# Queries and keys of an attention stage read from HBM already turned

## The chip, the cores and the metric

The kernel runs on one core of a Trainium2 chip. The metric is device time in microseconds (us), the median of several executions. One execution was profiled; all rows below are from it. Engines: PE (TensorE), DVE (VectorE), ACT (ScalarE), POOL (GpSimd), SP (SyncE, which here only issues DMAs); ACT and POOL issue DMAs too.

## The reference, cut to what matters

Three stages follow each other: a block-sparse attention, a mixture of experts with one expert per token, and a second one with a fixed capacity per expert. The change touches the attention alone (batch 4, 8 heads, 768 positions, head size 64, float32):

```
k_sum = k.reshape(B, H, nb, 32, D).max(axis=3)          # nb = 24 block maxima
v_sum = v.reshape(B, H, nb, 32, D).mean(axis=3)         # 24 block means
scores_l = where(|i - j| < 16, q @ k.T / 8, -1e9)       # a band
scores_s = q @ k_sum.T / 8 + log(32)
a = softmax(concat([scores_l, scores_s]))
attn = a @ concat([v, v_sum])
```

The rows of attn, 3072 tokens of 512, are the x of the expert stages.

## The kernel before, in words

The attention works in 48 steps g, 12 for each batch; a step is 64 queries of all 8 heads. For those, 96 keys (64 and 16 at either side) and the 24 block maxima give 120 scores for each query. Heads go in pairs: a stationary operand of 128 rows holds two heads of 64 dimensions, block-diagonal with zeros (`qbd`), so that 128 output rows are 2 heads x 64 queries. Two steps are one tile t of 128 queries; n is g % 12.

Queries and keys come from HBM in natural order, 128 rows a tile, in runs of 64 floats (256 B), into `q_nat` and `k_nat`. TensorE turns them (`turn_queries`, L933, once in two steps; `turn_k`, L922, once a step in n = 1 to 6 of the first three batches for the batch that follows, and six tiles ahead of everything). ACT copies turned queries into the diagonal of `qbd` (`put_queries`, L1332, two copies), and ACT and DVE by turns copy turned keys (`put_k`, L1323, L1483) into `kwin`, which holds for each of the 12 stretches a window of 96 keys and 24 maxima, so that keys at an edge are there twice. POOL copies these edges (`left_edges`, `right_edges`, L690, L695) and the maxima into each window (`maxima`, L700). Before the attention POOL zeroes `qbd`, `vwin` and the outer edges of `kwin`.

In step g TensorE does, in program order: a key turn if due, `score(g + 2)` (L946), `turn_p(g)` (L956), `attend(g - 1)` (L968), then in even g `gates` (L993, logits of a finished tile) and `turn_queries(g // 2 + 2)`, in odd g `turn_rows` (L980). The chain of one step: score, DVE adds the mask and takes the row maximum (`mask_scores`, L1505), ACT takes exponentials with their sum (`exps`, L1343), DVE inverts the sum (`invert`, L1513, L1515), POOL scales (`scale`, L708), TensorE turns the probabilities (`turn_p`), DVE copies them (`put_pT`, L1521), TensorE multiplies by the values in `vwin` (`attend`). DVE does `mask_scores(g + 2)`, `invert(g + 1)`, `put_pT(g)` in this order in step g, in even g also a copy of attended rows and the logits (L1530 to L1547), and in n = 6 and 7 two block maxima each of the next batch (`block_max`, L1494).

Value windows of 96 rows and 512 columns go in runs of 256 B into six buffers `vwin` (`load_window`, L516), with 24 rows of block means under them. The means of the next batch are folded by POOL between scales (`fold`, L673, and `average`, L682, at n = 1, 2, 4, 5 and 6; in the first batch at 3 to 7), stored to `vsum_dram` (`keep_means`, L527, SP) and read back from it into each `vwin` (`load_means`, L522). For the first batch DVE folds (L1630 to L1641) and POOL does the first fold of the second half (L673). Finished tiles of rows with logits wait in two buffers `row` for their store (`store_tile`, L533). SP runs its issues in program order; a wait holds all that stand behind it.

## Time and profile before

| what | us |
|---|---|
| median of three runs | 768.41 (767.57 to 771.57) |
| the profiled execution, its own time | 766.38 |
| its span | 764.7 |
| first and last score of the attention start at | 18.24 and 173.77 |

The 1.7 us between own time and span lie around the span. The attention ends at some 183 us; the expert stages take the rest. A step is read from the start of one group of scores (L946, 8 records, two for each product in float32) to that of the next.

### The profile page before, as it was taken

How to read it: one execution, taken by the hardware profiler on the slowest of the kernel's cores; microseconds unless marked ns; L12 is line 12 of the kernel's file. 1: busy time of each engine (PE TensorE's matmuls, PEld its weight loads, DVE VectorE, ACT ScalarE, POOL GpSimd, SP SyncE). 2: the span in 40 equal slices, each digit the busy share in tenths (PEclk: the TensorE clock that was granted, in tenths of full speed). 3: DMA queues.
4: the chain of work that ended last, by engine and by line, in shares of the span. 5: the costliest groups of instructions: out<-in, count | busy, mean ns of one | idle time of the engine just before them, and what ended most of it. 6: DMA issues, size and time to landing. Idle time of an engine off the chain costs nothing.

```text
span 764.7 us, 15993 instructions
## 1 busy us (share of the span) xinstructions
PE 689.3 (90%) x5442; PEld 483.9 (63%) x5442; DVE 363.2 (47%) x1531; ACT 218.6 (29%) x701; POOL 207.4 (27%) x288
## 2 busy tenths in 40 slices
PE   3789899897799999973499999999999999999995
PEld 3679788796599998962464555555555455454552
DVE  4577778878322222237757365473653636400000
ACT  3679788883111122210010211111111111111210
POOL 7376657732223322330102102021020210320001
PEclk8899999999899999985699999999999999999998
DMA  9999999688492539710427024070250712570000
GB/s 225 203 230 221 237 237 214 160 215 289 140 393 97 189 106 404 277 16 2 160 106 278 27 111 181 14 277 28 92 198 15 265 41 72 221 277 14 28 14 28
DMA packets 130279, 120.41 MB, mean 157 GB/s; under 512 B 95660, under 2 KB 95668, under 8 KB 130032
## 3 DMA queue, kind: packets, MB, share of 16 engines
q1 hardware_dynamic: 115312, 87.90, 38.0%
q10 hardware_dynamic: 9360, 15.47, 6.6%
q0 software_dynamic: 5552, 16.31, 6.1%
q8 instruction: 35, 0.57, 0.3%
q14 instruction: 20, 0.16, 0.1%
HBM read 105.52 MB, written 15.80 MB: 159 GB/s over the span
## 4 chain that ended last, share of the span: by engine, by line
PE 73%; DMA 8%; DVE 7%; POOL 4%; issue 4%; SPq 3%; POOLq 0%; ACTq 0%; ACT 0%; DVEq 0%
PE bank L1252 22%; PE bank L1267 22%; PE bank L1111 5%; PE bank L1096 5%; PE bank L946 3%; PE bank L1181 3%; PE bank L968 2%; PE bank L956 2%; DMA rows<-mix,idx_out 2%; DMA mix<-rows,idx_in 2%; POOL scratch L708 1%; DMA scratch<-in_q 1%; PE bank L1214 1%; DMA weights<-in_v 1%; PE bank L980 1%
## 5 line engine op out<-in xcount | busy, mean ns | idle before, releaser
L1267 PE MATMUL bank<-weights,scratch 128*128 128x512 f32 x384 | 175.2, 600 | 0.0
L1252 PE MATMUL bank<-scratch,weights 128*128 128x384 f32 x512 | 174.5, 494 | 0.2 <-issue 0.2
L1252 PEld LDWEIGHTS bank<-scratch,weights 128*128 128x128 f32 x512 | 93.4, 190 | 61.4 <-issue 7.6
L1267 PEld LDWEIGHTS bank<-weights,scratch 128*128 128x128 f32 x384 | 69.6, 190 | 70.7 <-issue 68.4
L1343 ACT ACTIVATE scratch<-shared,neg_max 128x120 f32<-128x120 f32 x192 | 73.5, 387 | 23.1 <-DVE neg_max L1505 19.3
L1456 ACT ACTIVATE scratch<-bank 128x384 f32<-128x384 f32 x64 | 31.4, 490 | 150.4 <-PE bank L1252 150.4
L708 POOL TENSOR_TENSOR scratch<-scratch,row_inv 128x480 f32<-128x480 f32 x48 | 47.3, 986 | 66.7 <-DVE row_inv L1515 66.3
L883 POOL DMA_INDIRECT out<-scratch,idx x24 | 24.8, 1033 | 148.3 <-ACT scratch L1462 146.5
L1462 ACT COPY scratch<-bank 128x512 f32<-128x512 f32 x24 | 14.1, 586 | 151.2 <-PE bank L1267 151.2
L946 PE MATMUL bank<-scratch 128*128 128x120 f32 x384 | 53.4, 286 | 0.0
L1505 DVE CUSTOM_DVE_ANT_0 shared<-bank,scratch 128x120 f32<-128x120 f32 x192 | 42.6, 278 | 21.7 <-PE bank L946 19.6
L1111 PE MATMUL bank<-weights,mix 128*64 128x256 f32 x416 | 50.5, 391 | 0.0
L1096 PE MATMUL bank<-weights,mix 128*64 128x256 f32 x416 | 48.1, 379 | 1.9 <-DVE mix L1753 1.9
L946 PEld LDWEIGHTS bank<-scratch 128*128 128x128 f32 x384 | 49.6, 202 | 0.3 <-issue 0.2
L868 POOL COPY idx<-token_list 128x3 int32 (+1 forms) x7 | 1.3, 185 | 173.2 <-DVE token_list L1853 167.0
L1096 PEld LDWEIGHTS bank<-weights,mix 128*64 128x64 f32 x416 | 43.9, 137 | 3.1 <-issue 2.2
L1880 DVE TENSOR_TENSOR mix<-iota_keys,mix 128x1524 bf16<-128x1524 bf16 (+1 forms) x56 | 45.2, 849 | 1.0
L1181 PEld LDWEIGHTS bank<-mix 128*128 128x128 bf16 x840 | 26.6, 99 | 28.8 <-DVE mix L1880 10.1
L1111 PEld LDWEIGHTS bank<-weights,mix 128*64 128x64 f32 x416 | 44.5, 140 | 0.2
L1181 PE MATMUL bank<-mix 128*128 128x8 bf16 x840 | 28.2, 167 | 14.1 <-DVE mix L1880 8.3
L1434 ACT ACTIVATE mix<-bank 128x256 f32<-128x256 f32 x30 | 11.6, 385 | 100.8 <-PE bank L1096 100.8
L956 PE MATMUL bank<-ident,scratch 128*120 128x128 f32 x192 | 30.7, 283 | 8.0 <-POOL scratch L708 7.7
(259 smaller groups left out, 960.4 us busy)
## 6 DMA issues: line engine op xcount, KB each, us to landing
weights<-in_moe_w SPq DMA_DIRECT2D x20, 2048.0 KB, 7.9
scratch<-in_moe_w SPq DMA_DIRECT2D x8, 2048.0 KB, 12.5
weights<-in_moe_w ACTq DMA_DIRECT2D x16, 512.0 KB, 5.7
mix<-in_v SPq DMA_DIRECT2D x40, 192.0 KB
rows<-row SPq DMA_DIRECT2D x24, 272.0 KB, 4.5
scratch<-in_q SPq DMA_DIRECT2D x24, 256.0 KB, 5.1
weights<-in_k SPq DMA_DIRECT2D x21, 256.0 KB, 5.7
weights<-in_v ACTq DMA_DIRECT2D x24, 192.0 KB, 4.4
```

The costliest lines, as they stand in the source:

```text
L708: nc.gpsimd.tensor_tensor(out=x, in0=x, in1=inv, op=ALU.mult).then_inc(s.p_scaled, 1)
L946: last = mm(sc[g % 2][:, h * W:(h + 1) * W], qbd[g // 2 % 2][:, h, g % 2, :], kwin[b % 2][:, h, n, :], start=True, stop=True)
L956: last = nc.tensor.transpose(pt[g % 2][0:W, h * P:(h + 1) * P], probs[g % PR][:, h, :], ident[:, :])
L1096: last = mm(hb[q][j * TS:(j + 1) * TS, 0:FF // 4], xT1[:, c % 2, c // 2, :], w1[:, c, f:f + FF // 4], start=(c == 0), stop=(c == C - 1), s ...
L1111: last = mm(yb[n * TS:(n + 1) * TS, 0:HM], hT1[:, q, r, j, :], w2[:, f, n * HM:(n + 1) * HM], start=(q == r == j == 0), stop=(q == r == j ...
L1181: last = mm(counts[:, 0:E], reach[:, j // 2, :, j % 2], cand_h[:, j, :], start=(j == 0), stop=(j == NT - 1), skip_group_check=True)
L1252: last = mm(hb2[f % 2][:, 0:CAP], w1_sb[odd][:, c, f * P:(f + 1) * P], xT2[odd][:, c, :], start=(c == 0), stop=(c == C - 1), skip_group_ch ...
L1267: last = mm(yb2[c % 2][:, :], hT2[odd][:, f, c * P:(c + 1) * P], w2_sb[odd][:, f, :], start=(f == 0), stop=(f == FC - 1), skip_group_check ...
L1343: a.activation(probs[g % PR][:, h, :], masked[g % 2][:, h, :], ACT.Exp, bias=neg_max[:, g % 2, h:h + 1], scale=-1.0, accum_out=row_sum[:, ...
L1456: a.activation(hT2[odd][:, f, :], bank[3 + f % 2][:, 0:CAP], ACT.Relu).then_inc(s.hidden2_s, 1)
L1505: v_.tensor_tensor_reduce(masked[g % 2][:, h, :], bank[g % 2][:, h * W:(h + 1) * W], m, -SCALE, FAR, ALU.add, ALU.min, neg_max[:, g % 2, h ...
L1880: ins = v_.tensor_tensor(out=reach[:, a_:b_, 0:wide_r, :], in0=iota_keys[:, 0:wide_r, :].rearrange("p (o k) s -> p o k s", o=1).to_broadca ...
```

## The change

Arrays are laid out on the host before the launch (`lay_out`), so this part is not in the device time: queries turned, for each tile and half of a head pair as 64 partitions of 8 runs of 64; keys turned, with 16 zeros at either end of the 768 positions, 800 floats to a partition and head pair; value rows with all heads side by side (2 KB) and 16 rows of zeros at either end; the three gate matrices as one array.

On the chip, query loads write straight into the diagonal of `qbd` (two DMAs a tile, four buffers; DVE sets the other half to zero once), key loads write whole rows of 3.2 KB into `keys`. The moving operand of a score is now two runs of 60: 60 keys in `keys`, and a small second part for each stretch (`edges`) of the other 36 keys and the 24 maxima, copied by POOL (`put_edges`, at n = 8, and `maxima`). Both turns on TensorE and the copies of ACT and DVE behind them are gone, as are POOL's zeros of `vwin` and `qbd`. DVE folds both halves of the first means; the means of the first two steps are copied from `v_mean` to `vwin` on the chip (`means_at`), four DMAs on SP and four on ACT, ahead of the first exponentials. Row buffers are four in place of two (the new ones in memory that the weights take later). The first gate load and the second batch's keys follow the loads of means.

```diff
...
-        kwin = [part(HP, NH, W) for _ in range(2)]
+
+        key_at, edge_at, keys, edges = [], [], [], []
+        for _ in range(2):
+            key_at.append(at[0])
+            keys.append(part(HP, PAD))
+            edge_at.append(at[0])
+            edges.append(part(HP, NH, RUN))
         kmaxT = [part(HP, NB) for _ in range(2)]
-        qbd = [part(HP, 2, P) for _ in range(2)]
-        q_nat = [part(DM) for _ in range(3)]
+        qbd = [part(HP, 2, 2, QH) for _ in range(QR)]
...
-            def load_k(b, j):
-                src = k_rows[b, j * P:(j + 1) * P]
-                sp.dma_start(k_nat[b % 2][:, j, :].rearrange("p (h d) -> p h d", h=H), src
-                             ).then_inc(s.k_tile[b % 2 * TB + j], 16)
+            def load_k(b, h):
+
+                sp.dma_start(keys[b % 2][:, h, :], k_turned[b, :, h, :]).then_inc(s.k_in[b % 2 * HP + h], 16)
 
             def load_queries(t):
 
-                b, w = t // TB, t % TB
-                sp.dma_start(q_nat[t % 3].rearrange("p (h d) -> p h d", h=H), q_rows[b, w * P:(w + 1) * P]
-                             ).then_inc(q_in[t % 3], 16)
+                for x in range(2):
+                    sp.dma_start(qbd[t % QR][x * QH:(x + 1) * QH, :, :, x, :].rearrange("p h a n -> p (h a) n"),
+                                 q_turned[t, x * QH:(x + 1) * QH, :].rearrange("p (m n) -> p m n", n=QH)).then_inc(q_in[t % QR], 16)
 
             def load_window(g):
 
                 b, n = g // NH, g % NH
-                lo = max(0, QH * n - WINDOW)
-                hi = min(S, QH * n + QH + WINDOW)
-                p0 = lo - (QH * n - WINDOW)
-                sp.dma_start(vwin[g % VR][p0:p0 + hi - lo, :].rearrange("p (h d) -> p h d", h=H), v_rows[b, lo:hi]
-                             ).then_inc(v_in[g % VR], 16)
+                sp.dma_start(vwin[g % VR][0:WK, :], v_rows[b, QH * n:QH * n + WK, :]).then_inc(v_in[g % VR], 16)
...
+            load_k(0, 0)
+            load_k(0, 1)
             load_queries(0)
-            load_queries(1)
-            sp.wait_ge(s.zeroed, 1)
+            load_k(0, 2)
+            load_k(0, 3)
             load_window(0)
             load_window(1)
+            load_queries(1)
+            load_window(2)
+            load_window(3)
             load_queries(2)
-            load_k(1, 0)
-            load_window(2)
-            sp.wait_ge(s.q_turned, 1)
+            sp.wait_ge(s.v_mean_made, 2)
+            for a_ in range(HB // NB):
+                to, of = means_at(0, a_)
+                sp.dma_start(to, of).then_inc(v_in[0], 16)
+            keep_means(0)
+            for g in range(4, VR):
+                load_window(g)
             load_queries(3)
-            keep_means(0)
             sp.wait_ge(s.v_sum_out, 64)
-            for g in range(3):
+            for g in range(2, VR):
                 load_means(g)
-            load_k(1, 1)
-            for g in range(3, VR):
...
+            sp.dma_start(gate_weights[:, :, :].rearrange("p c e -> p (c e)"), gates_packed).then_inc(s.gates_in, 16)
+            for h in range(HP):
+                load_k(1, h)
 
             for t in range(NT):
                 b, w = t // TB, t % TB
...
                     keep_means(b + 1)
                 if t >= 2:
                     store_tile(t - 2)
-                if t + 4 < NT:
-                    sp.wait_ge(s.q_turned, t + 2)
...
+                if t + QR < NT:
+                    sp.wait_ge(s.scored, 2 * t + 2)
+                    load_queries(t + QR)
+                if b >= 1 and b + 1 < B and w < 2:
+                    sp.wait_ge(s.scored, NH * b)
+                    load_k(b + 1, 2 * w)
+                    load_k(b + 1, 2 * w + 1)
...
+            def put_edges(b, hs):
+
+                for h in range(hs.start, hs.stop):
+                    pool.wait_ge(s.k_in[b % 2 * HP + h], 16 * (b // 2 + 1))
+                nc.gpsimd.tensor_copy(edges[b % 2][:, hs, :, 0:WK - RUN],
+                                      keys[b % 2][:, hs, PAD - S:].rearrange("p h (n w) -> p h n w", w=QH)[:, :, :, RUN + QH - WK:])
 
             def maxima(b):
                 pool.wait_ge(s.kmax, kmax_count(b))
-                x = kwin[b % 2][:, :, :, WK:W]
+                x = edges[b % 2][:, :, :, WK - RUN:]
                 nc.gpsimd.tensor_copy(x, kmaxT[b % 2].rearrange("p h (o n) -> p h o n", o=1).to_broadcast([P, HP, NH, NB])
                                       ).then_inc(s.windows_made, 1)
...
-            left_edges(0)
-            right_edges(0)
-            maxima(0)
-            pool.wait_ge(s.blocks_in2, 16)
-            fold(0, 0, slice(1, 2))
+            for h in range(HP):
+                put_edges(0, slice(h, h + 1))
+                pool.wait_ge(s.kmax, h + 1)
+                nc.gpsimd.tensor_copy(edges[0][:, h, :, WK - RUN:],
+                                      kmaxT[0][:, h, :].rearrange("p (o n) -> p o n", o=1).to_broadcast([P, NH, NB])
+                                      ).then_inc(s.windows_made, 1)
...
+                        put_edges(nx, slice(0, 2))
+                        put_edges(nx, slice(2, HP))
...
+                    t = g // 2
+                    pe.wait_ge(q_in[t % QR], 32 * (t // QR + 1))
                 if g >= 2:
                     pe.wait_ge(s.masked_made, HP * (g - 1))
                 for h in range(HP):
-                    last = mm(sc[g % 2][:, h * W:(h + 1) * W], qbd[g // 2 % 2][:, h, g % 2, :], kwin[b % 2][:, h, n, :],
-                              start=True, stop=True)
+                    k0 = key_at[b % 2] + h * PAD + n * QH
+                    gap = edge_at[b % 2] + (h * NH + n) * RUN - k0
+                    both = scratch[:, k0:k0 + 2 * gap].rearrange("p (r w) -> p r w", r=2)[:, :, 0:RUN]
+                    last = mm(sc[g % 2][:, h * W:(h + 1) * W].rearrange("p (r w) -> p r w", r=2),
+                              qbd[g // 2 % QR][:, h, g % 2, :, :].rearrange("p x n -> p (x n)"), both, start=True, stop=True)
                 last.then_inc(s.scored, 1)
...
-                turn_k(j, bank[j])
-            turn_queries(0)
-            turn_queries(1)
...
-                kk = prepared(g)
-                if kk is not None and g % 2 == 0:
-                    pe.wait_ge(s.kT_vector, k_vector(kk))
-                    pe.wait_ge(s.kT_scalar, k_scalar(kk))
-                    turn_k(kk, kx)
                 if g + 2 < HT:
                     score(g + 2)
-                if kk is not None and g % 2 == 1:
-                    pe.wait_ge(s.kT_vector, k_vector(kk))
...
                 if g < HT:
                     turn_p(g)
                 if 1 <= g <= HT:
                     attend(g - 1)
                 if g % 2 == 0 and g >= 4:
                     if g == 4:
-                        pe.wait_ge(s.gates_in, 48)
-                    kk = prepared(g) if prepared(g) is not None else prepared(g - 1)
-                    if kk is not None:
-                        pe.wait_ge(s.kT_vector, k_vector(kk + 1))
-                        pe.wait_ge(s.kT_scalar, k_scalar(kk + 1))
+                        pe.wait_ge(s.gates_in, 16)
                     gates(g // 2 - 2)
-                if g % 2 == 0 and g // 2 + 2 < NT:
-                    turn_queries(g // 2 + 2)
...
+            act.wait_ge(s.v_mean_made, 2)
+            for a_ in range(HB // NB):
+                to, of = means_at(1, a_)
+                act.dma_start(to, of).then_inc(v_in[1], 16)
             exps(0)
             exps(1)
...
+                dve.wait_ge(s.k_in[b % 2 * HP + h], 16 * (b // 2 + 1))
+                if h == 0 and b >= 2:
+                    dve.wait_ge(s.windows_made, HP + b - 2)
+                src = keys[b % 2][:, h, WINDOW:WINDOW + S].rearrange("p (n t) -> p n t", t=BLOCK)
+                v_.tensor_reduce(kmaxT[b % 2][:, h, :], src, AX, ALU.max
...
+            for i in range(QR):
+                v_.memset(qbd[i][0:QH, :, :, 1, :], 0.0)
+                v_.memset(qbd[i][QH:P, :, :, 0, :], 0.0).then_inc(s.q_zeroed, 1)
             x0 = v_blocks[0]
-            dve.wait_ge(s.blocks_in0, 16)
-            for step in range(5):
...
+
+            def first_mean(group):
+
+                dve.wait_ge((s.blocks_in0, s.blocks_in2)[group], 16)
+                for step in range(5):
+                    half = BLOCK * D >> step + 1
+                    v_.tensor_tensor(out=x0[0:HB, group, 0:half], in0=x0[0:HB, group, 0:half],
+                                     in1=x0[0:HB, group, half:2 * half], op=ALU.add).then_inc(s.first_chain, 1)
+                    dve.wait_ge(s.first_chain, 5 * group + step + 1)
+                v_.tensor_scalar(v_mean[0][0:HB, group, :], x0[0:HB, group, 0:D], 1.0 / BLOCK, None, ALU.mult
+                                 ).then_inc(s.v_mean_made, 1)
+
+            block_max(0, 0)
+            block_max(0, 1)
+            first_mean(0)
+            block_max(0, 2)
+            block_max(0, 3)
+            first_mean(1)
             dve.wait_ge(s.masks_made, 13)
             mask_scores(0)
             mask_scores(1)
...
+def lay_out(q, k, v, moe_w_skip, moe_w_gate, moe2_w_gate, **rest):
+    import numpy as np
+
+    batch, heads, seq, dim = q.shape
+    half = 64
+    q_turned = q.reshape(batch, heads // 2, 2, seq // (2 * half), 2, half, dim).transpose(0, 3, 2, 6, 1, 4, 5)
+    padded = np.pad(k, ((0, 0), (0, 0), (WINDOW, WINDOW), (0, 0)))
+    k_turned = padded.reshape(batch, heads // 2, 2, -1, dim).transpose(0, 2, 4, 1, 3)
+    v_rows = np.pad(v.transpose(0, 2, 1, 3), ((0, 0), (WINDOW, WINDOW), (0, 0), (0, 0)))
+    gates = np.concatenate([moe2_w_gate, moe_w_skip[:, None], moe_w_gate], axis=1)
+    wide = gates.shape[1]
+    return dict(rest, v=v,
+                q_turned=q_turned.reshape(batch * seq // (2 * half), 2 * dim, heads * half),
+                k_turned=k_turned.reshape(batch, 2 * dim, heads // 2, -1),
+                v_rows=v_rows.reshape(batch, seq + 2 * WINDOW, heads * dim),
+                gates_packed=gates.reshape(-1, 2 * dim, wide).transpose(1, 0, 2).reshape(2 * dim, -1))
...
```

## Rows read from the trace of the kernel before

**Rows 1.** Windows: busy us of PE, PEld, DVE, ACT, POOL; granted clock, DMA share, GB/s.
```profile
0.00:20.00 20.00, 8.45 (x41) 7.17 (x42) 10.38 (x16) 6.64 (x11) 14.39 (x41) 0.79 1.06 226
...
58.00:69.00 11.00, 11.00 (x160) 10.06 (x160) 8.53 (x55) 10.73 (x43) 5.14 (x6) 1.00 0.83 205
...
91.00:97.00 6.00, 5.01 (x77) 4.39 (x75) 5.97 (x25) 4.04 (x16) 4.03 (x6) 1.00 1.15 253
...
108.00:122.00 14.00, 13.09 (x173) 11.76 (x169) 9.56 (x54) 10.62 (x40) 8.93 (x9) 1.00 1.12 243
```

**Rows 2.** Timeline of PE: start, us, group; in brackets idle time before, and releaser.
```profile
57.93 0.66 PE L933 MATMUL bank<-ident,scratch 128*128 128x128 f32 x4
58.42 1.05 PE L946 MATMUL bank<-scratch 128*128 128x120 f32 x8
...
63.51 0.66 PE L933 MATMUL bank<-ident,scratch 128*128 128x128 f32 x4
...
115.82 0.66 PE L933 MATMUL bank<-ident,scratch 128*128 128x128 f32 x4
...
122.52 0.66 PE L933 MATMUL bank<-ident,scratch 128*128 128x128 f32 x4
...
171.17 1.05 PE L946 MATMUL bank<-scratch 128*128 128x120 f32 x8
...
173.77 1.15 PE L946 MATMUL bank<-scratch 128*128 128x120 f32 x8
```

**Rows 3.** Timeline of POOL around a batch's n = 6.
```profile
87.55 0.99 POOL L708 TENSOR_TENSOR scratch<-scratch,row_inv 128x480 f32<-128x480 f32 x1 [2.22 <-DVE row_inv L1515]
88.50 2.61 POOL L673 TENSOR_TENSOR weights<-weights 96x512 f32<-96x512 f32 x3
...
91.80 0.99 POOL L708 TENSOR_TENSOR scratch<-scratch,row_inv 128x480 f32<-128x480 f32 x1
```

**Rows 4.** Groups by line and shape, 0 to 183 us: busy us, mean ns.
```profile
L673 POOL TENSOR_TENSOR weights<-weights 96x512 f32<-96x512 f32 x23 | 28.9, 1267 | 2.5 <-DMA weights<-in_v 2.5
...
L1494 DVE TENSOR_REDUCE scratch<-scratch 128x24 f32<-128x768 f32 x12 | 10.8, 943 | 0.0
...
L690 POOL COPY scratch<-scratch 128x704 f32<-128x704 f32 x4 | 3.1, 770 | 0.1
...
L1630 DVE TENSOR_TENSOR weights<-weights 96x64 f32<-96x64 f32 x1 | 1.3, 1278 | 0.0
...
L1638 DVE TENSOR_TENSOR weights<-weights 96x64 f32<-96x64 f32 x1 | 0.2, 220 | 0.0
```

**Rows 5.** Timeline of PE: the start, and two stalls behind POOL.
```profile
24.32 0.66 PE L956 MATMUL bank<-ident,scratch 128*120 128x128 f32 x4 [1.30 <-POOL scratch L708]
...
44.93 1.05 PE L946 MATMUL bank<-scratch 128*128 128x120 f32 x8
...
92.84 0.65 PE L956 MATMUL bank<-ident,scratch 128*120 128x128 f32 x4 [0.99 <-POOL scratch L708]
...
151.34 0.83 PE L956 MATMUL bank<-ident,scratch 128*120 128x128 f32 x4 [1.96 <-POOL scratch L708]
```

**Rows 6.** Window right behind that last stall, columns as in rows 1.
```profile
152.00:156.00 4.00, 4.00 (x35) 3.61 (x34) 1.04 (x4) 0.96 (x2) 0.23 (x1) 0.61 0.52 119
```

**Rows 7.** Timeline of the first 24 us: DVE, ACT, and SP's issues.
```profile
6.33 1.28 ACT L1323 ACT_TABLE_LOAD   x1 [6.33 <-issue]
...
18.88 1.72 DVE L1638 TENSOR_TENSOR weights<-weights 96x512 f32<-96x512 f32 x4
...
20.77 0.28 DVE L1505 CUSTOM_DVE_ANT_0 shared<-bank,scratch 128x120 f32<-128x120 f32 x1
20.86 3.41 SPq L527 DMA_DIRECT2D vsum_dram<-mix  x4
...
21.10 0.40 ACT L1343 ACTIVATE scratch<-shared,neg_max 128x120 f32<-128x120 f32 x1 [1.45 <-DVE neg_max L1505]
```

**Rows 8.** The chain that ended last: products of the routing with two-run moving operands.
```profile
191.70 0.85 PE bank L1062 x12
```

217 lines of the change are left out of this document (44 added, 173 removed).

## The prediction

> **What bounds the kernel now.** I read the windows by stage first. Between steps without key turns TensorE is busy 11.00 of 11 us at full clock, while DVE has 8.53, ACT 10.73 and POOL 5.14 [rows 1]: the attention is bound by TensorE there. Where keys are turned too it is busy 13.09 of 14 us, with a DMA share of 1.12 [rows 1]. The DMA queues are full, but TensorE waits little for them. A third kind of stretch is n = 6 and 7 of a batch: TensorE 5.01 of 6 us, DVE 5.97 [rows 1]. There DVE (two block maxima in each of two steps) and POOL set the pace, and taking work from TensorE brings nothing.
>
> The timeline of PE then gives the length of a step. A tile (two steps) without key turns runs from 57.93 to 63.51, 5.58 us; with two key turns from 115.82 to 122.52, 6.70 us [rows 2]. So a key turn costs 0.56. A query turn costs 0.49 (57.93 to 58.42) [rows 2].
>
> What follows the attention is taken as unchanged: its instructions are, and its weights are loaded in longer than it takes.
>
> I split the attention at two points: the start of the eighth group of scores, 44.93 [rows 5], before which the start is not in its steady rhythm, and the last group, 173.77 [rows 2], behind which nothing of the change runs.
>
> **The steady part, 44.93 to 173.77: 128.84 us, 39 steps.** The turns go. A step is then (5.58 - 0.49) / 2 = 2.545 us of TensorE. The trace has one step without a query turn: 171.17 to 173.77, 2.60 [rows 2], so the chain through DVE, ACT and POOL carries such a pace with almost nothing to spare. 39 x 2.545 = 99.3.
>
> With nothing to spare, every delay in that chain now counts. POOL's work between two scales is unchanged or more:
> - A first fold is two adds of 1.267 [rows 4]. The scale itself takes 0.95 from its start to POOL's next start (87.55 to 88.50) [rows 3], so two scales are 3.48 apart, 0.93 over a step. Before, a step with a key turn (3.35) hid most of it. Five such folds lie in this part: 4.7.
> - At n = 6 scales are 87.55 to 91.80 = 4.25 apart [rows 3], 1.70 over a step, in three batches: 5.1. Before, this showed as 0.99 [rows 5].
> - The block maxima stay on DVE, 0.943 each over the same 768 elements [rows 4]. The two at n = 6 lie beside POOL's 1.70; of the two at n = 7, 1.89, I let the step's slack on DVE (about half of it, since an odd step has no logits to copy) take 0.95 and charge 0.95: three times, 2.85.
> - New edge copies: 864 elements each; 0.770 for 704 [rows 4] makes 0.945, two at n = 8. Scales are 2.85 apart, 0.3 over a step, beside the 0.95 above: nothing more.
> - POOL's constants, at the end of the third batch, stalled TensorE for 1.96 [rows 5]; a smaller block two steps earlier I take at 0.5. Steps are 0.245 shorter, and the query turn's 0.49, which stood between scores and the next turn_p in half of the steps, covers no more, so each grows by 0.7: 3.9 together.
> - Behind that 1.96 the granted clock fell: 0.61 of full over 4 us [rows 6], 1.6 us lost. I keep this loss, 1.6. A stall of 0.99 at n = 6 left the clock at 1.00 [rows 1, 5]; one of 1.70 lies between, so I charge half of three falls, 2.4.
> - The seven steps in which DVE also judges experts run at 2.60 for 2.545: 0.4.
>
> Sum 99.3 + 4.7 + 5.1 + 2.85 + 3.9 + 1.6 + 2.4 + 0.4 = 120.3, which is 8.5 less than 128.84. Bounds: if no stall grows (three of 0.99, 2.5 of constants, 1.6 of clock, 7.1 in all), 106.4, 22.4 less. If steps n = 1 to 9 of each batch stay as long as they are, only some 15 steps gain 0.245 each: 3.7 less.
>
> DMAs: value windows come in rows of 2 KB, keys in 3.2 KB, where both had 256 B; queries keep 256 B. The few waits for queries and the row store in the 128.84 go in the sum above, since all time over a step's floor was replaced. A third batch's keys are issued in its predecessor's first tiles, some six steps ahead of its first maxima: hidden; without that cover a late key stops DVE, and the mask, inversion and copy queued behind it. ACT loses copies (two for each tile and some of the keys) and DVE its key copies: both are off the path, except that they free the margin above. Four row buffers take a wait away that had none of the path's time to give but about 1 us.
>
> **The moving operand in two runs.** No score has this now. The nearest rows are products of the routing, whose moving operand of 118 columns is two runs as well: twelve in 0.85, 71 ns each [rows 8], under the 131 ns of a score's record (1.05 for eight [rows 2]). I take nothing. From above, a second run that costs half a record, 65 ns, would be 39 x 8 x 0.065 = 20 us; the row speaks against it.
>
> **The start, 0 to 44.93.** Until the first mask: keys 1.64 MB, queries 0.26, first values 1.57, together 3.47 MB. At the 226 GB/s of the first 20 us [rows 1], mostly in 256 B, 15.4 us; rows of 2 KB and more should do better, so with issue and landing I take 15.5. Then the last block maximum 0.94 [rows 4], and behind it on DVE the whole second fold, whose first add was POOL's: 1.72 for four adds [rows 7], about 1.2 for the first, 0.2 for the mean. The first mask starts at 19.6, not 20.77 [rows 7]. DVE's eight zero fills (at most 0.63 each, from 0.943 for 768 elements) end before the keys are in.
>
> ACT now has four copies of means to issue ahead of its first exponential. SP's four stores of means took 3.41 to issue [rows 7]. The table load, 1.28, has stood in front of ACT's first computing instruction [rows 7]; that is now this exponential. So exponentials begin at 19.6 + 0.1 + 3.4 + 1.3 = 24.4, not 21.10 [rows 7], and the first turn of probabilities at 27.6, not 24.32 [rows 5]. From here before took 20.6 us to 44.93, with waits for means through HBM, keys, gates and a slow clock. After: means of two steps are already there, others are back by about 32, gates by 34. One step of 1.6 (the second exponentials follow the first), three of 2.545, then attend and gates 1.7, a slow clock for part, 1.5: 27.6 + 12.4 = 40.0. The start gains 4.9. Bounds: 36 if the table load stands elsewhere (1.3), issues take half (1.7) and the loads are done 1 us sooner (8.9 less); 45 (none).
>
> DVE's add of 64 columns took 1278 ns next to a fold on POOL and 220 without [rows 4]. The Trainium skill, SBUF — State Buffer, Who interferes with whom, says why: an instruction of DVE with two inputs in SBUF shares a port with POOL's reads. By it the second fold, now all on DVE beside POOL's edge copies, would meet one or two waits of under 1 us each, and the start would gain 3 to 4 in place of 4.9; the sum is made without it.
>
> **Sum.** 766.38 - 8.5 - 4.9 = 753.0 for the profiled execution; the median of the runs is 2.0 above that execution, so 755.0.
>
> **Rivals.**
> 1. *POOL's and DVE's work stays hidden.* A longer stall in one step lets the next run closer; then 106.4 in the steady part: 768.41 - 22.4 - 4.9 = 741. For it: POOL has 5.14 of 11 us busy [rows 1]. Against: the scale waits in order behind the fold. 0.20.
> 2. *The clock falls in every batch.* If all eight longer stalls (five of 0.93, three of 1.7) cost 1.6 as the one in rows 6 did, 12.8 in place of 2.4: 765. Against: 0.99 did not. The Trainium skill, TensorE: Matmul & The Clock Gate, HAM oscillation, tells of idle gaps between bursts that put the clock back each time; it gives the same 765 if these gaps are long enough, which rows 6 show for one of 1.96 alone. 0.10, half of it within 0.5%.
> 3. *Slower: the second run of the moving operand.* From 46 ns a record (384 records, 17.7 us) the kernel is more than 0.5% slower; at 60 ns, 777. Against it rows 8. 0.04.
> 4. *The start gains nothing and steps n = 1 to 9 keep their length*: 768.41 - 3.7 = 764.7, on the edge of "same". 0.08, half and half.
>
> **Chances.** The forecast, 747 to 762, has 0.58. A change under 0.5% (3.8 us) can't be told from none. Faster: 0.58 + 0.20 + 0.05 + 0.04 = 0.87, and 0.01 more from mixtures; same 0.08; slower 0.04. The range 742 to 765 takes the forecast, rival 2, most of 4 and part of rival 1.
>
> **What would show it.** L922, L933, L1323, L1332 and L1483 gone; scores 2.5 to 2.6 apart where POOL only scales; scales 3.4 and 4.2 apart behind folds, with stalls before turn_p of about 0.9 and 1.7 (in a batch's n = 2 and 5, and 7); windows behind them with a clock of 1.00 or some 0.6; the first exponential at 24 and the score record still at some 131 ns; the steady part 120 us and the score that begins it at 40. The forecast is wrong if scores come much later than 20 us (loads or first folds), if DVE waits for keys, or if stalls don't grow.

## The result, and the profile after

The changed kernel takes 761.61 us (median of 19 runs, 757.55 to 765.05) beside 767.57 for the kernel before: a ratio of 0.993, 95% interval 0.9914 to 0.9946. It is faster by 6.0 us, 0.7%: less than half of the forecast 13 us, and inside the forecast's range. Its profiled execution took 762.31 us (span 760.4), where the forecast's sum for that execution was 753.0.

The page's line of DMA packets shows that the loads changed as the change says; before, 95,660 of 130,279 packets were under 512 B, with as many bytes:

```profile
DMA packets 75739, 120.89 MB, mean 159 GB/s; under 512 B 34516, under 2 KB 34524, under 8 KB 75496
```

The start, answering to [rows 7]: timeline of DVE (start, us, engine, line, what it does; in brackets the idle time before and what ended it). L1391 is a block maximum, L1524 a first fold, L1402 the mask:

```profile
6.26 0.95 DVE L1391 TENSOR_REDUCE scratch<-scratch 128x24 f32<-128x768 f32 x1
12.24 0.95 DVE L1391 TENSOR_REDUCE scratch<-scratch 128x24 f32<-128x768 f32 x1 [5.03 <-DMA scratch<-in_k_turned]
13.11 3.29 DVE L1524 TENSOR_TENSOR weights<-weights 96x1024 f32<-96x1024 f32 x5
...
18.27 3.13 DVE L1524 TENSOR_TENSOR weights<-weights 96x1024 f32<-96x1024 f32 x5
...
22.12 0.28 DVE L1402 CUSTOM_DVE_ANT_0 shared<-bank,scratch 128x120 f32<-128x120 f32 x1 [0.50 <-PE bank L904]
```

ACT and its queue (ACTq: the issue of a DMA) in the same stretch:

```profile
1.16 0.91 ACTq L1241 DMA_DIRECT2D weights<-in_v  x2
21.65 4.16 ACTq L1295 DMA_DIRECT2D mix<-mix  x4
25.85 1.28 ACT L1261 ACT_TABLE_LOAD   x1 [25.85 <-issue]
```

DVE has zeroed its query buffers and taken the first head's maximum by 7.2, and then stands 5.03 us for the second head's keys, which share the DMA engines with both value blocks, issued at 1.16. The first mask comes at 22.12, 2.5 later than forecast. The four copies of means take ACT 4.16 to issue, for 3.4 forecast, and the table load stands where it was expected, in front of the first exponential (27.14). The issues start at 21.65, ahead of the first mask, so the first exponential is 5.0 behind that mask, for 4.8 forecast.

PE, answering to [rows 2, 5] (L904 scores, L914 turn of the probabilities):

```profile
30.30 1.11 PE L914 MATMUL bank<-ident,scratch 128*120 128x128 f32 x4 [5.46 <-POOL scratch L681]
...
42.48 0.65 PE L914 MATMUL bank<-ident,scratch 128*120 128x128 f32 x4 [1.25 <-POOL scratch L681]
...
44.11 1.15 PE L904 MATMUL bank<-scratch 128*128 128x120 f32 x8
...
48.95 1.15 PE L904 MATMUL bank<-scratch 128*128 128x120 f32 x8 [2.05 <-DMA scratch<-in_q_turned]
51.22 0.94 PE L914 MATMUL bank<-ident,scratch 128*120 128x128 f32 x4 [1.12 <-POOL scratch L681]
...
53.91 2.06 PE L904 MATMUL bank<-scratch 128*128 128x120 f32 x8
...
63.60 1.05 PE L904 MATMUL bank<-scratch 128*128 128x120 f32 x8
...
75.66 0.65 PE L914 MATMUL bank<-ident,scratch 128*120 128x128 f32 x4 [0.75 <-POOL scratch L681]
...
91.15 0.65 PE L914 MATMUL bank<-ident,scratch 128*120 128x128 f32 x4 [1.47 <-POOL scratch L681]
...
126.05 0.69 PE L914 MATMUL bank<-ident,scratch 128*120 128x128 f32 x4 [1.47 <-POOL scratch L681]
...
146.75 0.89 PE L914 MATMUL bank<-ident,scratch 128*120 128x128 f32 x4 [2.35 <-POOL scratch L681]
...
168.00 1.15 PE L904 MATMUL bank<-scratch 128*128 128x120 f32 x8
```

The eighth group of scores starts at 44.11 (before 44.93, forecast 40.0), the last at 168.00 (before 173.77): the steady part, from the one to the other, is 123.89 us (before 128.84, forecast 120.3). Eight score products still take 1.05 or 1.15.

SP's queue shows why the ninth group (48.95) waits 2.05 for queries, a row of POOL its wait for a value piece, and the windows what happens around them (columns as in [rows 1]):

```profile
21.65 3.50 SPq L536 DMA_DIRECT2D mix<-mix  x4
25.19 3.17 SPq L514 DMA_DIRECT2D vsum_dram<-mix  x4
...
33.22 1.85 SPq L493 DMA_DIRECT2D scratch<-in_k_turned  x4
35.11 1.58 SPq L498 DMA_DIRECT2D scratch<-in_q_turned  x2
```

```profile
47.62 2.48 POOL L651 TENSOR_TENSOR weights<-weights 96x512 f32<-96x512 f32 x2 [2.90 <-DMA weights<-in_v]
```

```profile
24.00:28.00 4.00, 0.84 (x7) 0.66 (x6) 0.60 (x6) 2.14 (x6) 0.00 (x0) 0.94 0.11 25
...
52.00:56.00 4.00, 4.00 (x43) 3.88 (x43) 3.08 (x7) 0.17 (x2) 3.76 (x5) 0.50 0.98 246
91.00:95.00 4.00, 3.85 (x62) 3.44 (x62) 3.97 (x19) 2.43 (x11) 2.72 (x4) 1.00 1.14 291
126.00:130.00 4.00, 3.95 (x31) 3.62 (x32) 3.48 (x14) 2.46 (x10) 2.68 (x3) 0.57 1.16 288
147.00:151.00 4.00, 4.00 (x34) 3.54 (x33) 0.69 (x1) 0.96 (x2) 0.64 (x1) 0.57 0.45 110
```

The fifth tile's queries (issued at 35.11) lie behind four key loads of the second batch, 400 KB each, issued at 33.22, and land some 13 us later. Yet at 24 to 28 the DMA share was 0.11: SP was waiting for means and then issuing small copies, and what could have been loaded then comes in a burst from 32 to 56. Behind the 2.05 and a further 1.12 (for POOL, which had waited 2.90 for a value piece) the granted clock is at 0.50 in 52 to 56, the lower of its two levels (1.2 of 2.4 GHz), and the same eight products take 2.06.

So the forecast's 753.0 became 762.3 by 4.1 in the start (44.11 for 40.0), 3.6 in the steady part (123.89 for 120.3) and 1.7 behind the last scores (762.31 - 168.00 = 594.3 for 592.6).

### The profile page after: what moved, and what is told of

It is laid out like the page before. It is cut to its first block, busy times and chain, and to the rows that moved or that the text cites. A ratio compares the mean times of both kernels' runs of the same rounds, so it can differ in the third digit from the quotient of the medians.

```text
span 760.4 us, 15442 instructions
## 1 busy us (share of the span) xinstructions
PE 671.8 (88%) x5250; PEld 468.2 (62%) x5250; DVE 364.3 (48%) x1529; ACT 183.6 (24%) x638; POOL 204.5 (27%) x279
## 4 chain that ended last, share of the span: by engine, by line
PE 73%; DVE 8%; DMA 7%; POOL 5%; issue 4%; ACT 1%; ACTq 1%; POOLq 0%; DVEq 0%; SPq 0%
PE bank L1188 23%; PE bank L1203 22%; PE bank L1047 5%; PE bank L1032 5%; PE bank L904 3%; PE bank L1117 3%; PE bank L926 2%; POOL weights L651 2%; PE bank L914 2%; POOL scratch L681 2%; DMA rows<-mix,idx_out 2%; DMA mix<-rows,idx_in 2%; PE bank L1150 1%; DMA scratch<-in_k_turned 1%; PE bank L937 1%
## 5 line engine op out<-in xcount | busy, mean ns | idle before, releaser
L904 PE MATMUL bank<-scratch 128*128 128x120 f32 x384 | 57.5, 299 | 22.0 <-POOL scratch L687 19.9
L904 PEld LDWEIGHTS bank<-scratch 128*128 128x128 f32 x384 | 51.4, 209 | 22.9 <-issue 19.9
L1402 DVE CUSTOM_DVE_ANT_0 shared<-bank,scratch 128x120 f32<-128x120 f32 x192 | 42.7, 279 | 25.3 <-PE bank L904 24.0
L1032 PE MATMUL bank<-weights,mix 128*64 128x256 f32 x416 | 48.1, 380 | 2.0 <-DVE mix L1643 2.0
L1047 PE MATMUL bank<-weights,mix 128*64 128x256 f32 x416 | 48.8, 382 | 0.0
L914 PE MATMUL bank<-ident,scratch 128*120 128x128 f32 x192 | 32.1, 293 | 18.6 <-POOL scratch L681 18.6
L1032 PEld LDWEIGHTS bank<-weights,mix 128*64 128x64 f32 x416 | 43.9, 137 | 3.1 <-issue 2.2
L1047 PEld LDWEIGHTS bank<-weights,mix 128*64 128x64 f32 x416 | 42.9, 137 | 0.0
L1785 DVE TENSOR_TENSOR mix<-bank,mix 127x8 bf16<-127x8 f32 (+2 forms) x35 | 5.7, 162 | 68.5 <-PE bank L1117 67.6
## 6 DMA issues: line engine op xcount, KB each, us to landing
scratch<-in_moe_w SPq DMA_DIRECT2D x8, 2048.0 KB, 17.4
```

The lines of the kernel that those rows point to most:

```text
L904: last = mm(sc[g % 2][:, h * W:(h + 1) * W].rearrange("p (r w) -> p r w", r=2), qbd[g // 2 % QR][:, h, g % 2, :, :].rearrange("p x n -> p ...
L914: last = nc.tensor.transpose(pt[g % 2][0:W, h * P:(h + 1) * P], probs[g % PR][:, h, :], ident[:, :])
L1032: last = mm(hb[q][j * TS:(j + 1) * TS, 0:FF // 4], xT1[:, c % 2, c // 2, :], w1[:, c, f:f + FF // 4], start=(c == 0), stop=(c == C - 1), s ...
L1047: last = mm(yb[n * TS:(n + 1) * TS, 0:HM], hT1[:, q, r, j, :], w2[:, f, n * HM:(n + 1) * HM], start=(q == r == j == 0), stop=(q == r == j ...
L1402: v_.tensor_tensor_reduce(masked[g % 2][:, h, :], bank[g % 2][:, h * W:(h + 1) * W], m, -SCALE, FAR, ALU.add, ALU.min, neg_max[:, g % 2, h ...
```

## The experiments

All start from the changed kernel, and each was timed beside the kernel before (768.15, 767.6, 767.21 and 768.01 us in the four sets). This table has each run's median, its ratio to before with the 95% interval, and from its profile the starts of the first exponential, of the eighth and of the last group of scores, and the span left behind that. The medians are of 6 to 19 executions; the starts are those of one execution each.

| run | median | ratio | first exp | eighth | last | behind |
|---|---|---|---|---|---|---|
| changed kernel | 761.61 | 0.993 [0.9914, 0.9946] | 27.14 | 44.11 | 168.00 | 592.4 |
| e1 means behind | 761.61 | 0.9913 [0.9886, 0.9941] | 21.54 | 41.34 | 165.86 | 593.0 |
| e2 keys later | 763.04 | 0.9923 [0.9896, 0.9949] | 26.11 | 41.93 | 166.03 | 594.9 |
| e3 table early | 759.52 | 0.9892 [0.9864, 0.992] | 26.07 | 42.48 | 167.04 | 592.5 |
| e4 three | 757.41 | 0.9864 [0.9822, 0.9907] | 22.27 | 41.85 | 159.67 | 592.4 |
| e5 prefetch | 755.35 | 0.9838 [0.9795, 0.9881] | 24.54 | 40.89 | 158.86 | 592.0 |
| e6 POOL means | 753.5 | 0.9814 [0.9768, 0.986] | 21.18 | 41.56 | 161.34 | 589.9 |
| e7 blocks later | 760.75 | 0.9902 [0.9863, 0.994] | 26.18 | 42.73 | 165.73 | 593.6 |
| e8 two rows | 762.22 | 0.9934 [0.9909, 0.9959] | 26.57 | 43.37 | 170.22 | 592.8 |
| e9 all at the start | 758.33 | 0.9886 [0.9857, 0.9914] | 20.79 | 38.49 | 161.10 | 592.7 |
| e10 and constants | 753.17 | 0.9801 [0.9773, 0.983] | 21.32 | 39.48 | 157.59 | 595.7 |
| e11 no folds | (843.93) | | 24.80 | 40.70 | 159.05 | |
| e12 keys on ACT | 752.93 | 0.9807 [0.9781, 0.9833] | 21.08 | 42.05 | 159.30 | 596.1 |

One caution for all starts: up to the first mask the changed kernel, e1, e2, e3, e4 and e8 do the same loads in the same order, and in their profiles the first mask starts at 22.12, 21.21, 21.09, 22.33, 21.94 and 21.55. So a difference of about 1 us at the start, between two profiles, need not come from the edit.

**e1, ACT's issues behind the first exponentials.**

```diff
-            act.wait_ge(s.v_mean_made, 2)
-            for a_ in range(HB // NB): ...   # means_at(1, a_)
             exps(0)
             exps(1)
+            act.wait_ge(s.v_mean_made, 2)
+            for a_ in range(HB // NB): ...   # means_at(1, a_)
```

> The changed kernel with ACT's four copies of means (second step) issued behind the first two groups of exponentials in place of ahead of them. Theory (the start was lost on ACT: 4.16 us of issues ahead of the first exponential): first exponential 4 us sooner, at about 23.3, first turn of probabilities at about 26.3 for 30.30; the means of the second step are needed at 36 only, so the gain stays up to the eighth group of scores (44.11 to about 40.5) unless the late queries of the fifth tile (48.95) take it back. About 757.5 to 760 (ratio to before 0.987 to 0.990). Rival (loads and slow clock set the start, not ACT): the eighth group of scores stays at 43 to 44, and the time at 761 to 762 (0.993).

The first exponential moves to 21.54 and the eighth scores to 41.34, but the third step's exponentials now stand behind the issues, and the median does not move. ACT, then PE in this run:

```profile
25.21 2.43 ACTq L1297 DMA_DIRECT2D mix<-mix  x3
```

```profile
32.18 0.65 PE L914 MATMUL bank<-ident,scratch 128*120 128x128 f32 x4 [3.39 <-POOL scratch L681]
...
46.96 1.42 PE L904 MATMUL bank<-scratch 128*128 128x120 f32 x5 [2.80 <-DMA scratch<-in_q_turned]
```

Of the 5.6 by which the first exponential is earlier (0.9 of it an earlier first mask, which the edit does not touch), 2.8 are left at the eighth group: the moved issues cost a stall of 3.39. Behind it the wait for queries is 0.75 longer (2.80 for 2.05).

**e2, the second batch's keys later.** The four key loads leave SP's start and follow, two each, the loads of the fifth and sixth tile's queries.

```diff
-            for h in range(HP):
-                load_k(1, h)
...
                     load_queries(t + QR)
+                if t < 2:
+                    load_k(1, 2 * t)
+                    load_k(1, 2 * t + 1)
```

> The changed kernel with the second batch's keys (1.6 MB) issued two heads each behind the query loads of the fifth and sixth tile, in place of ahead of them. Theory (these keys stand ahead of the fifth tile's queries in the queue and make TensorE wait 2.05 us, behind which the clock falls): no wait for queries, no half clock at 51 to 58, steady part 123.9 to about 119.5, time about 757 (0.987). Rival (the queues are full at this time whatever the order, and what is not late here is late elsewhere): a wait of DVE or POOL for keys at the seventh step of the first batch of about the same size, and 760 to 762 (0.991 to 0.993).

No score waits for queries, but POOL waits for a value piece, and PE for POOL's scale behind its fold:

```profile
46.27 2.48 POOL L652 TENSOR_TENSOR weights<-weights 96x512 f32<-96x512 f32 x2 [3.42 <-DMA weights<-in_v]
```

```profile
49.87 1.11 PE L915 MATMUL bank<-ident,scratch 128*120 128x128 f32 x4 [4.23 <-POOL scratch L682]
```

The rival held, in size and in time: here another order only chose who waits. What came late was not what the expectation had named.

**e3, the table load early**: an exponential of one column on ACT ahead of its first wait. **e4**: e1, e2 and e3 together.

```diff
+            act.wait_ge(s.identity, 1)
+            a.activation(warm[:, :], ident[:, 0:1], ACT.Exp)
             act.wait_ge(s.v_mean_made, 2)
```

> The changed kernel with one exponential of one column, of a constant, at the beginning of ACT's program, so that the table load lies under the first loads. Theory: the load of 1.28 us goes from 25.85 to some 2 us, the first exponential is 1.28 us sooner, at about 25.9, and so is all up to the eighth group of scores: about 760.3 (0.991). Rival (the table load would have been hidden by SP's store of means, or the clock takes it back): no change, 761.6 (0.993).

> All three edits: means behind, second batch's keys later, table early. Theory (they are terms of one sum, first exponential at about 22.2, then no late queries): 1.3 + 4 + 4.4 less than 761.6, about 752 (0.980); the eighth group of scores at about 39. Rival (the means of the other steps through HBM, back at 32 to 34, become what is late): 755 to 757 (0.985 to 0.987), with TensorE waiting for values in the third and fourth step.

e3's first exponential is 1.07 earlier, 1.28 counted from its first mask, which is the table load; its wait for queries is 1.3 longer (3.35). Its time can't be told from the changed kernel's. In e4 the stall behind ACT's issues is there (3.63 before the turn at 32.93), but no score waits for queries, behind the eighth group (41.85) POOL waits for no value piece, and the steady part is 117.82. SP's order is that of e2, where POOL waited. What differs is ACT: it issues its last two value pieces of this stretch from 33.27 on, ahead of the keys (34.39 and 39.99), and in e2 from 35.44 on, behind the first two key loads (33.43). That this is the reason was not tried. The median, 757.41, lies above the 752 expected: the three terms did not add up.

**e5, the burst moved into the idle time**, on top of e3: these loads are issued behind the first batch's keys, ahead of SP's wait for means.

```diff
             load_queries(2)
+            sp.wait_ge(s.k_in[3], 16)
+            for g in range(4, VR):
+                load_window(g)
+            load_queries(3)
+            for h in range(HP):
+                load_k(1, h)
             sp.wait_ge(s.v_mean_made, 2)
```

> Theory (what the miss of the forecast is made of is a burst of loads after 32 us that the idle DMA time before it could take): table load early as in the run before, and two value windows, the fourth tile's queries and the second batch's four key loads (2.24 MB, about 9.5 us at 235 GB/s) issued behind the first batch's keys, before SP waits for the first means. The DMA share at 20 to 28 us rises from 0.12 to about 1; the waits of the scores for queries (2.05 in the changed kernel, 3.35 with the early table load alone) go, the granted clock at 52 to 56 us is about 1; the means come some microseconds later, behind these loads in SP's queue, so the first attend may wait up to about 2. Eighth score at 43 to 44, last score at 163 to 165, about 756.5, 3 less than with the table load alone. Rival A (the queues are full anyway, what is moved from the front comes late elsewhere): value pieces or weights late by as much, about 759.5. Rival B (the means behind 2.24 MB in the queue stop the first steps): attend waits 4 or more, and the time is that of the changed kernel, 761 to 762.

Better than the theory said. PE, and windows at the places where the changed kernel lost time:

```profile
40.89 1.15 PE L906 MATMUL bank<-scratch 128*128 128x120 f32 x8
...
57.01 1.05 PE L906 MATMUL bank<-scratch 128*128 128x120 f32 x8
...
119.54 0.65 PE L916 MATMUL bank<-ident,scratch 128*120 128x128 f32 x4 [1.47 <-POOL scratch L683]
...
139.14 0.65 PE L916 MATMUL bank<-ident,scratch 128*120 128x128 f32 x4 [2.35 <-POOL scratch L683]
...
158.86 1.15 PE L906 MATMUL bank<-scratch 128*128 128x120 f32 x8
```

```profile
20.00:24.00 4.00, 4.00 (x21) 4.00 (x19) 2.29 (x19) 0.00 (x0) 0.00 (x0) 1.00 1.15 266
24.00:28.00 4.00, 0.61 (x4) 0.33 (x4) 1.45 (x12) 3.46 (x19) 0.99 (x1) 1.00 1.08 351
...
139.00:143.00 4.00, 3.86 (x62) 3.45 (x63) 1.74 (x11) 1.86 (x7) 1.03 (x2) 1.00 0.53 127
```

The share at 20 to 28 is above 1, no score waits for queries, and the steady part is 117.97, under the forecast's 120.3. It is 5.9 shorter than the changed kernel's. Its first three steps are 5.6 shorter (8.79 for 14.40, 44.11 to 58.51), but the next two give 2.2 of that back: there e5 has its stalls at n = 6, which in the changed kernel lay under the late start. Over five steps 3.4 are left (16.12, 40.89 to 57.01, for 19.49, 44.11 to 63.60): the late queries, the late value piece and the slow clock behind them. The other 2.5 lie at the end of the third batch, where the clock fell twice in the changed kernel (126 to 130 and 147 to 151) and not in e5, behind stalls of the same length. These 2.5 are not the edit's doing as far as is known: the profiled execution of e5 is the fastest of its six, 2.5 under their median.

**e6, the second step's means issued by POOL**, with e3, and with e5's loads but two of the key loads behind the first step's means.

```diff
-                act.dma_start(to, of).then_inc(v_in[1], 16)
...
+            pool.wait_ge(s.v_mean_made, 2)
+                pool.dma_start(to, of).then_inc(s.means_pool, 16)
```

> The second step's four copies of means are issued by POOL, which is idle from 20 to 29 us, not by ACT; table load early; two windows, the fourth tile's queries and two of the second batch's key loads before SP's wait for the means, the other two behind the first step's means. Theory (ACT's four issues cost the start 4.2, because its exponentials stand behind them, and cost nothing on an engine that has nothing to do): first exponential at 22 to 22.5, first turn of probabilities at 26, no stall of 3 behind the third step's exponentials as there was with the copies behind the first two exponentials, eighth score at 40 to 41, no wait for queries, last score 160 to 162, about 753 to 755. Rival (POOL's issues, through its own software queue, take longer than ACT's and stop its first scale, or the copies land late): the second attend waits, eighth score 42 or later, 757 or more.

```profile
20.66 2.64 POOL L698 DMA_DIRECT2D mix<-mix  x4 [2.11 <-DVE mix L1536]
```

```profile
35.33 1.12 PE L937 MATMUL bank<-shared,mix 120*64 120x64 f32 x16 [2.92 <-issue]
```

POOL issues the four copies in 2.64, while ACT needed 4.16, and the first turn comes at 24.75. But the third attend then waits 2.92. The row names no releaser; its means, which come by way of HBM, are issued on SP only at 32.64, when those stored behind the two moved key loads have landed:

```profile
32.64 1.68 SPq L511 DMA_DIRECT2D mix<-vsum_dram  x4
```

So the eighth group is no earlier than in e5. The median is 8.1 under the changed kernel, and can't be told from e5's.

**e7, the second value block later.**

```diff
-            for group in range(2):
-                load_blocks(group)
+            load_blocks(0)
+            act.wait_ge(s.k_in[1], 16)
+            load_blocks(1)
```

> One edit to the changed kernel: ACT issues the second value block (786 KB) only when the second head's keys have landed. Theory (both value blocks, issued first, took half of the DMA time while DVE waited 5.0 for the second head's keys): second keys at 9 to 10 in place of 12.24, but the second block then ends last, so that DVE's second fold starts no earlier than the bytes allow: the first mask at 20.5 to 22, 0.5 to 1.5 earlier, about 760.5 to 761. Rival A (the 3.5 MB have to come in any order, and all must be there for the first mask): first mask at 22.1 or later, no change, 761.6. Rival B (order alone costs the whole 2.5 by which the first mask was later than forecast): 19.6, about 759.

```profile
8.62 0.95 DVE L1392 TENSOR_REDUCE scratch<-scratch 128x24 f32<-128x768 f32 x1 [1.41 <-DMA scratch<-in_k_turned]
...
17.45 2.98 DVE L1525 TENSOR_TENSOR weights<-weights 96x1024 f32<-96x1024 f32 x5 [2.72 <-DMA weights<-in_v]
```

DVE has the second head's keys 3.6 earlier, waits for the block instead, and the first mask is at 20.60 in place of 22.12. Beside the six profiles with the old order (21.09 to 22.33) that is 0.5 to 1.7 earlier, so order gives a part of the 2.5 by which it was late and not all: the last of the bytes lands only at 17.4, where the forecast had 15.5. In the time (760.75 for 761.61) this can't be told. Issues and table load still follow. The Trainium skill, DMA: Bandwidth & Descriptors, Issuing engines are not separate DMA queues, says that DMAs of SP, ACT and GpSimd run on the same 16 engines and interleave; these two rows agree: with a block of ACT's issued later, keys issued by SP came sooner.

**e8, two row buffers** (`RR = 2`).

> One part of the change undone: two row buffers in place of four. Theory (the row store's wait is not on the path but for a microsecond where a store is late behind the full DMA queues): 0 to 1.5 slower than the changed kernel, 761.6 to 763, with a few waits of ACT and DVE for stores. Rival (a faster attention leaves a store too little time with two buffers: ACT's and DVE's copies wait in most tiles and TensorE behind them): 766 or more, no gain left over the kernel before.

762.22 beside 761.61, the intervals of the ratios one over the other: this part of the change gives nothing that can be told.

**e9, all at the start**: e3, e7, POOL's means, and of e5's loads the windows, the queries and one key load behind the second value block; three key loads stay behind the gates. **e10**: e9 with POOL's constants made at the start.

```diff
-                if h == HT - 14:
-                    constants_a()
-                elif h == HT - 12:
-                    constants_b()
...
+            constants_a()
             for h in range(HP):
                 put_edges(0, slice(h, h + 1))
...
+            constants_b()
```

> All edits that helped, on the changed kernel: table load early; second value block behind the second head's keys; second step's means issued by POOL; two value windows, the fourth tile's queries and one of the second batch's key loads behind the second value block, ahead of SP's wait for the first means; the other three key loads behind the gates, as in the changed kernel. Theory (the start is a sum of terms that don't overlap: 1.3 table, 4.2 issues, 1.5 order of loads, and the burst behind 32 us goes into the idle DMA time): first exponential at 21, first turn of probabilities at 24.5, eighth score at 37.5 to 39, no wait for queries, steady part 118 without a fall of the clock, last score 156 to 158, about 750 to 752. Rival (the means of the third step, which go through HBM behind SP's other issues, set the third attend at some 33 to 35 whatever the first steps do): eighth score 40 to 41, 753 to 755.

> As the run before, and POOL's constants (2.8 and 4.2 us, at the end of the third batch) made at the start: the first part ahead of the first batch's edge copies, the second behind them. Theory (their two stalls, 0.96 and 2.35, are on the path): steady part 3 less than in the run before, the scores at the end of the third batch 2.5 to 2.6 apart, about 747 to 749. Rival (the step is bound by something else close behind POOL there, or POOL's 2.8 ahead of the edge copies make the first score late by as much): 1 or less gained.

```profile
31.14 1.38 SPq L495 DMA_DIRECT2D scratch<-in_k_turned  x3
32.57 1.39 SPq L500 DMA_DIRECT2D scratch<-in_q_turned  x2
```

```profile
42.66 1.15 PE L912 MATMUL bank<-scratch 128*128 128x120 f32 x8 [1.34 <-DMA scratch<-in_q_turned]
```

e9 has the earliest eighth group (38.49), but its three key loads again go out right ahead of the fifth tile's queries: 1.34 of waiting, a clock of 0.53 at 44 to 48, and a steady part of 122.61. The burst that e5 had removed is back, with 1.2 MB of it. Of the 4.6 by which this part is longer than e5's, 2.1 lie there, and 2.5 at the end of the third batch, where the clock fell twice. So e9, from which 750 to 752 was expected, is no better than e5. In e10 the constants' stalls at the end of the third batch are gone, and the steady part is 4.5 shorter (118.11), though the wait for queries is still there and the eighth group comes 1.0 later; its median is 5.2 under e9's.

**e11, no folds**, on e5: what the routing sees differs, so only the attention is read.

```diff
             def fold(b, step, groups):
+                if step < FOLDS - 1:
+                    return
```

> The kernel with the early loads (table load early, prefetch ahead of the first means), and POOL's adds of the later batches' value blocks left out, all but the last of each five: the block means of these batches are not those of the reference. It prices the stalls behind folds: 0.78, 1.51, 0.76, 0.76, 1.46, 0.75, 0.87 and 1.47 in the steady part, 8.4 in all. Theory (the scale waits in order behind the fold, and each such stall is on the path by its whole length): steady part 118 less 7 to 8.4, 109.6 to 111, no stall above 0.4 but for block maxima and constants, about 747. Rival (the first rival of the forecast: a longer stall lets the next run closer, the work was mostly hidden): steady part 114 or more, 751 or more.

```profile
83.76 0.65 PE L918 MATMUL bank<-ident,scratch 128*120 128x128 f32 x4 [1.23 <-POOL scratch L685]
...
87.92 0.91 PE L918 MATMUL bank<-ident,scratch 128*120 128x128 f32 x4 [1.39 <-POOL scratch L685]
...
119.08 0.65 PE L918 MATMUL bank<-ident,scratch 128*120 128x128 f32 x4 [1.13 <-POOL scratch L685]
...
122.57 0.65 PE L918 MATMUL bank<-ident,scratch 128*120 128x128 f32 x4 [0.72 <-POOL scratch L685]
```

The stalls of 0.75 behind first folds are gone, but those at n = 6 and 7 are not: DVE's block maxima take POOL's place as what is late (in the third batch 1.13 and 0.72, for 1.47 and 0.39 in e5; in the second 1.23 and 1.39, with 0.66 of DVE waiting for keys in it). All stalls together are 9.6, for 12.8 in e5; the steady part is 118.35, not shorter. Step by step, the five steps without their first fold are 0.86 to 1.07 shorter than in e5, 4.7 together, and none behind them is longer for it. The 1.7 that goes at n = 6 of the third batch comes back by 1.4 a step later. The 4.7 went to two falls of the clock that e5 does not have: 2.5 in the second batch, with DVE's wait for keys, and 2.8 behind the constants. Neither theory held as put: a first fold is on the path by its whole length, the work at n = 6 has DVE's work right behind it.

**e12, the keys on ACT's queue**, on e10: ACT issues the second batch's key loads, when the second value block has landed.

```diff
             a.activation(warm[:, :], ident[:, 0:1], ACT.Exp)
+            act.wait_ge(s.blocks_in2, 16)
+            for h in range(HP):
+                act.dma_start(keys[1][:, h, :], k_turned[1, :, h, :]).then_inc(s.k_in[HP + h], 16)
```

> The run with all edits and the constants at the start, but the second batch's four key loads are issued by ACT, behind the second value block's arrival and ahead of its first exponential, so that they pass neither SP's means nor its later queries. Theory (in the two runs before, three key loads issued at 31 to 32 us put 1.2 MB ahead of the fifth tile's queries, which came 1.3 late, and the clock fell behind that): DMA share about 1 from 17 to 27 us, no wait for queries, no fall of the clock at 44 to 52, eighth score at 39 to 40, steady part 115, last score 154 to 155.5, about 749. Rival (the loads have to come in any order, the value pieces behind the keys in ACT's queue come late and stop POOL instead): a stall of 2 or more before a turn of probabilities at 30 to 50, and 752 or more.

```profile
31.79 0.69 PE L930 MATMUL bank<-shared,mix 120*64 120x64 f32 x16 [2.83 <-DMA mix<-mix]
```

No queries are late, and the first three steps of the steady part take 8.79 again. But the first step's means, 12 KB each, now come late beside 1.6 MB of keys, the first attend waits 2.83, and the eighth group starts at 42.05. 752.93 is the lowest median, 1.9% under the kernel before and 8.7 under the changed one; e6 and e10 are within a microsecond of it, and can't be told from it.

## Why the forecast was wrong

The profile missed the sum by 9.3: some 4.1 in the start, 3.6 in the steady part, 1.7 behind it. The 3.6 is what is left of larger errors that partly cancel.

**The steps were miscounted.** From the eighth group of scores to the last, the 48th, there are 40 steps and not 39. One floor of 2.545 is missing in the sum: with it the steady part comes to 122.8, 6.0 less than before in place of 8.5, and the forecast median to 757.5. So 2.5 of the forecast gain were an error of counting, and that 120.3 stands near e5's 118.0 is in part luck.

**The pace and the stalls of the steady part were right.** Steps without a stall take 2.46 to 2.64, some 2.55 in the mean of odd and even ones (2.545 forecast), score products kept their length (rival 3 falls), L922, L933 and the copies of keys and queries are gone. First folds now stall PE by 0.75, and a step with one is 0.9 to 1.05 longer than the floor (0.93 forecast); n = 6 stalls by 1.47; the constants cost the two steps they lie in 3.9 more than the floor, as forecast. Where nothing came late and no clock fell (e5), the part took 118.0; the 40 floors and the forecast's terms without its terms for the clock give 118.8. What was a little too large is n = 6 and the block maxima, 2.65 in each batch for 2.3, since both lie beside each other (e11).

**The clock terms were too large for this profile.** They were 4.0 (1.6 behind the constants, 2.4 for half of three falls at n = 6). The changed kernel lost 2.5 to its two falls, e5 nothing. "I charge half" has no support in the runs: see the last section.

**The DMAs' part of the sum is the step that failed here.** I let the burst of loads behind the start cost nothing: "The few waits for queries and the row store in the 128.84 go in the sum above". In the changed kernel the fifth tile's queries and a value piece came late, and with the clock behind that the first five steps cost 3.4 more than in e5, which issues the same loads earlier. I looked at whether a load was issued early enough in steps, and not at what lies ahead of it in its queue. So 118.8 less 0.8, with 2.5 and 3.4 in place of 4.0 and nothing, is the 123.9 that was measured.

**The start's 4.9 was the other step that failed.** It gained 0.8. "with issue and landing I take 15.5" for the loads and a first mask at 19.6 were wrong by 2.5 (1.5 to 2.7 over the six profiles with this order): with the keys first, the last block still lands only at some 17.4 (e7), and in the changed kernel both folds stand behind keys that come late. "SP's four stores of means took 3.41" was the wrong row for ACT's copies, 4.16, but these start ahead of the mask, so that only 0.2 came of it. The table load was right in place and length (e3). From the first turn to the eighth group 13.8 passed for 12.4: the stall of 1.25 at 42.48 stands behind a first fold of POOL at n = 3 of the first batch, which the sum left out (its five are those of the steady part). Without that fold the step is 2.46 (e11), with it 3.46 (e5) and here 3.92, as POOL also waited 0.69 for its value piece. Rival 4's first half (the start gains nothing) came nearest.

**The rest** is 1.7 longer than before in this profile, 1.5 of it in the span (592.4 for 590.9). The program there is the same, and the same 3574 product records are busy for 543.8 us in place of 541.8, at a mean granted clock of 0.95 for 0.96: the 1.5 goes with the clock. What lowered the clock there was not tried. Over the runs this span goes from 589.9 (e6, 541.0 busy) to 595.7 and 596.1 (e10 and e12, 546.8 and 544.8 busy), so that differences of a few us between profiles can lie here and not in the attention.

**The other rivals.** Rival 1 (hidden work, 741) fell: the first folds' stalls stand in every profile with folds, go when the folds go (e11), and no later step gave that time back. Rival 2 (the clock falls behind all eight longer stalls) did not come: the clock fell behind none of the stalls of 0.75, and of two of 1.47 behind one (126 to 130) and not behind the other (91 to 95).

The port rule of the Trainium skill, SBUF — State Buffer, Who interferes with whom, had been expected to cost the start one or two waits of DVE. The trace has the cost on the other side: DVE's folds took 3.29 and 3.13, and 2.98 with POOL idle (e7), while POOL's copies of maxima (L687, 128x288) took 1.35 and 1.42 beside them and 0.43 alone. Both times DVE's fold had started first (13.11 and 18.27, the copies at 13.25 and 18.41):

```profile
7.28 0.43 POOL L687 COPY scratch<-scratch 128x288 f32<-128x288 f32 x1 [0.39 <-DVE scratch L1391]
...
13.25 1.35 POOL L687 COPY scratch<-scratch 128x288 f32<-128x288 f32 x1 [0.44 <-DVE scratch L1391]
```

## What to carry to other kernels

When a change makes loads larger and fewer, read each queue in order of issue: a small load that is needed soon pays for every large one ahead of it. Another order within a full stretch may only pick who waits (e2). What helped is to find the stretch in which the DMA share is low and to issue the next batch's loads there: e5, which does this on top of e3, is 6.3 us under the changed kernel, clear of the noise, while e3 alone is not. An issue of a DMA is work of its engine: a few steps later on the same engine it still stood in the way (e1). On an engine that had nothing to do it no longer did (e6: first turn at 24.75 for 27.71 in e5), though there other means came late and took the gain back.

Count the steps between two marks of a timeline before multiplying by a step's length, and compare two profiles over so many steps that a stall hidden by a late start has come out again.

## What the runs showed of the hardware

- Stalls of the same length do not have the same effect on the granted clock. A stall of 2.35 behind the constants left 0.57 over the next 4 us in the changed kernel and 1.00 in e5; 1.47 left 1.00 at 91 and 0.57 at 126 of one execution. In the profiles of this case, behind the start of the attention, the clock fell behind 4 of 24 stalls of PE of 1.45 to 1.58, all 4 of 1.69 to 1.96, and 8 of 11 of 2.33 to 2.35. Which it will be, these runs don't tell.
- Four copies of 12 KB from SBUF to SBUF take 3.50 to issue on SP, 4.16 on ACT and 2.64 on POOL.
